# An mLSTM-like scan and two feed-forward layers: last columns on VectorE, tile 1 turned into three banks, h split in the value's PSUM bank

### Which function is being tuned?

```python
for t in range(S):                                   # S = 768, per batch and head
    m_new = np.maximum(f_gate[:, :, t] + m, i_gate[:, :, t])
    f_stab = np.exp(f_gate[:, :, t] + m - m_new)
    i_stab = np.exp(i_gate[:, :, t] - m_new)
    C = f_stab * C + i_stab * outer(vt, kt)          # 40 x 40
    n = f_stab * n + i_stab * kt
    y[:, :, t] = sigmoid(o) * (C @ qt) / np.maximum(np.abs(n . qt), 1.0)
...
xn = x / rms * rms_g                                 # 1536 x 320
g = xn @ w_gate                                      # 320 x 1536
h = g * sigmoid(g) * (xn @ w_val)
x = h @ w_out                                        # 1536 x 320
...
h = x @ w_in                                         # 320 x 2048
out = np.maximum(0.01 * h, h) @ w_out                # 2048 x 320
```

### Which lines change?

- ScalarE no longer keeps the last columns of the decays of tiles 0 and 1; VectorE copies them in halves, each ahead of the product that overwrites it.
- Tile 1 is turned (transposed) into three banks, two full parts and the odd one, and each part is released by itself. ScalarE reads one of them into `x_hi`, VectorE the other, and the first gate product waits for each part on its own.
- Layer one's h is written into the value's PSUM bank instead of an SBUF buffer, and `high1` and `low1` read it there. The next value product therefore waits until `low1` is done, where it waited for `hidden1`.
- In some steps the order changes on VectorE (h before the end of a tile, the second half of the scores behind the split) and on ScalarE (the square and the weight copy behind the high part).
- In the gates' first columns the scan of sums goes ahead of a subtraction.

```diff
+        def main_ps(n, k):
+            return (turned_ps(n), turns[0])[k][:, 0:P] if n == 1 else turned_ps(n)[:, k * P:(k + 1) * P]
...
+        def h_first(s):
+            return beside(s - 1)["S"] and beside(s - 1)["O"]
...
             def keep_last(n):
                 act.wait_ge(decay_done, 2 * n + 2)
-                if n >= FIRST:
-                    act.wait_ge(kw_done, n - 1)
+                act.wait_ge(kw_done, n - 1)
...
             def x_high(n):
+                tok = slice(n * P, (n + 1) * P)
+                if n == 1:
+                    act.wait_ge(consts_in, 16)
+                    act.wait_ge(t_part, 1)
+                    nc.scalar.activation(x_hi[:, 0, tok], main_ps(n, 0), ACT.Copy, scale=rms_sb[:, 0:1])\
+                        .then_inc(xhi_part[0], 1)
                 act.wait_ge(t_done, n + 1)
...
-                nc.scalar.activation(h_hi[:, r, cols], hid[:, r, 0:width(s)], ACT.Copy).then_inc(hi_done, 1)
+                nc.scalar.activation(h_hi[:, r, cols], value_ps[:, 0:width(s)], ACT.Copy).then_inc(hi_done, 1)
...
             for n in range(FIRST):
                 for z in range(2):
                     decay(n, z)
-                keep_last(n)
...
-                if EARLY_W + s - 1 < NF1:
+                weights_last = work["T"] or work["O"] and beside(s)["S"]
+                if EARLY_W + s - 1 < NF1 and not weights_last:
                     hi_weights(EARLY_W + s - 1)
...
-                for n in work["O"]:
+                for n in work["O"] if not h_first(s) else ():
                     square(n)
                 for n in work["T"]:
                     x_high(n)
                 high1(s) if s < STEPS1 else high2(s, s % RING)
+                if h_first(s):
+                    for n in work["O"]:
+                        square(n)
+                if EARLY_W + s - 1 < NF1 and weights_last:
+                    hi_weights(EARLY_W + s - 1)
...
-            nc.vector.memset(fg[:, 0:1], 0.0)
-            then(nc.vector.tensor_tensor(ig[:, now], ig[:, now], stab[:, now], ALU.subtract))
+            then(nc.vector.memset(fg[:, 0:1], 0.0))
             nc.vector.tensor_tensor_scan(acum[:, now], restart[:, now], fg[:, now], 0.0, ALU.mult, ALU.add)\
                 .then_inc(a_done, 1)
+            then(nc.vector.tensor_tensor(ig[:, now], ig[:, now], stab[:, now], ALU.subtract))
...
-                dve.wait_ge(last_done, n + 1)
+                if n < FIRST:
+                    dve.wait_ge(decay_done, 2 * n + z + 1)
+                    w = expo[:, n, :].rearrange("p (h t) -> p h t", h=H)[:, z::2, P - 1:P]
+                    nc.vector.tensor_copy(last_decay[:, n, z::2].unsqueeze(2), w).then_inc(first_kept, 1)
+                    dve.wait_ge(first_kept, 2 * n + z + 1)
+                else:
+                    dve.wait_ge(last_done, n - FIRST + 1)
...
                 for k in range(2):
-                    ins = nc.vector.tensor_scalar(x_hi[:, k, 0:P], turned_ps(0)[:, k * P:(k + 1) * P],
-                                                  rms_sb[:, k:k + 1], None, ALU.mult)
-                ins.then_inc(xhi_part, 1)
+                    nc.vector.tensor_scalar(x_hi[:, k, 0:P], main_ps(0, k), rms_sb[:, k:k + 1], None, ALU.mult)\
+                        .then_inc(xhi_part[k], 1)
+                dve.wait_ge(t_part, 2)
+                nc.vector.tensor_scalar(x_hi[:, 1, P:2 * P], main_ps(1, 1), rms_sb[:, 1:2], None, ALU.mult)\
+                    .then_inc(xhi_part[1], 1)
...
-                nc.vector.scalar_tensor_tensor(out=hid[:, s % 2, 0:n], in0=act_buf[:, s % 2, 0:n], scalar=0.5,
+                nc.vector.scalar_tensor_tensor(out=value_ps[:, 0:n], in0=act_buf[:, s % 2, 0:n], scalar=0.5,
                                                in1=value_ps[:, 0:n], op0=ALU.mult, op1=ALU.mult)\
                     .then_inc(hid_done, 1)
...
-                nc.vector.tensor_tensor(h_lo[:, r, cols], hid[:, r, 0:width(s)],
+                nc.vector.tensor_tensor(h_lo[:, r, cols], value_ps[:, 0:width(s)],
                                         h_hi[:, r, cols].bitcast(F32), ALU.subtract).then_inc(h_done, 1)
...
                     gated(s, width(s))
+                if h_first(s):
+                    hidden1(s, width(s))
                 for n in work["O"]:
                     finish(n)
-                for n in work["S"]:
+                for n in work["S"] if not h_first(s) else ():
                     scores(n, 1)
                 for n in work["R"]:
                     from_state(n)
-                if s < STEPS1:
+                if s == STEPS1:
+                    hidden2(s, s % RING)
+                elif not h_first(s):
                     hidden1(s, width(s))
-                else:
-                    hidden2(s, s % RING)
                 for n in work["R"]:
                     update_state(n)
+                if s == STEPS1:
+                    low2(s, s % RING)
+                else:
+                    x_first = beside(s)["R"] or s + 1 < STEPS1 and STEPS[s + 1][2] == 0
+                    if not x_first:
+                        low1(s)
                 for n in work["T"]:
                     x_low(n)
-                low1(s) if s < STEPS1 else low2(s, s % RING)
+                if s < STEPS1 and x_first:
+                    low1(s)
+                for n in work["S"] if h_first(s) else ():
+                    scores(n, 1)
...
             def value(s):
-                pe.wait_ge(hid_done, after(s - 1))
+                if s > 0:
+                    pe.wait_ge(h_done, s)
...
                 if s == STEPS1:
                     pe.wait_ge(gate_used, s)
+                elif s == STEPS1 + 1:
+                    pe.wait_ge(h_done, STEPS1)
```

More of the change, by code:

```diff
@@ L245, in build @@
         p_done = sem("p_done")
+        first_kept = sem("first_kept")
         last_done = sem("last_done")
@@ L260, in build @@
         first_xhi = sem("first_xhi")
-        xhi_part = sem("xhi_part")
+        t_part = sem("t_part")
+        xhi_part = [sem(f"xhi_part{k}") for k in range(2)]
         xlo_part = sem("xlo_part")
@@ L447, in weigh_keys @@
             def weigh_keys(n):
-                pool.wait_ge(last_done, n + 1)
+                if n < FIRST:
+                    pool.wait_ge(first_kept, 2 * n + 2)
+                else:
+                    pool.wait_ge(last_done, n - FIRST + 1)
                 pool.wait_ge(tok_in[n % 2], 16 * (n // 2 + 1))
@@ L572, in x_high @@
             def x_high(n):
-                act.wait_ge(t_done, n + 1)
+                tok = slice(n * P, (n + 1) * P)
                 if n == 1:
                     act.wait_ge(consts_in, 16)
[L576 to L580, removed]
-                    ins.then_inc(xhi_part, 1)
+                    act.wait_ge(t_part, 1)
+                    nc.scalar.activation(x_hi[:, 0, tok], main_ps(n, 0), ACT.Copy, scale=rms_sb[:, 0:1])\
+                        .then_inc(xhi_part[0], 1)
+                act.wait_ge(t_done, n + 1)
+                for k in range(2) if n > 1 else ():
+                    nc.scalar.activation(x_hi[:, k, tok], main_ps(n, k), ACT.Copy, scale=rms_sb[:, k:k + 1])
                 nc.scalar.activation(x_odd[0:ODD, tok], odd_ps(n), ACT.Copy,
@@ L840, in x_low_main @@
             def x_low_main(n):
-                if n == 1:
-                    dve.wait_ge(xhi_part, FIRST)
-                elif n:
+                if n < FIRST:
+                    for k in range(2):
+                        dve.wait_ge(xhi_part[k], n + 1)
+                else:
                     dve.wait_ge(xhi_done, n)
-                else:
-                    dve.wait_ge(first_xhi, 1)
                 tok = slice(n * P, (n + 1) * P)
@@ L849, in x_low_main @@
                     ins = nc.vector.scalar_tensor_tensor(
-                        out=x_lo[:, k, tok], in0=turned_ps(n)[:, k * P:(k + 1) * P],
+                        out=x_lo[:, k, tok], in0=main_ps(n, k),
                         scalar=rms_sb[:, k:k + 1], in1=x_hi[:, k, tok].bitcast(F32),
@@ L858, in x_low_odd @@
                     dve.wait_ge(xhi_done, n)
+                else:
+                    dve.wait_ge(first_xhi, 1)
                 tok = slice(n * P, (n + 1) * P)
@@ L1094, in turn @@
                 for k in range(2):
-                    nc.tensor.transpose(turned_ps(n)[:, k * P:(k + 1) * P], x[:, k * P:(k + 1) * P], ident_sb)
+                    ins = nc.tensor.transpose(main_ps(n, k), x[:, k * P:(k + 1) * P], ident_sb)
+                    if n == 1:
+                        ins.then_inc(t_part, 1)
                 nc.tensor.transpose(odd_ps(n), x[:, 2 * P:DM], ident_sb).then_inc(t_done, 1)
@@ L1107, in in_product @@
                 for j, (lhs, rhs) in enumerate(xs):
-                    if tiles and j == 0:
-                        pe.wait_ge(xhi_part, tiles)
+                    if tiles and j in (0, 2):
+                        pe.wait_ge(xhi_part[j // 2], tiles)
                     elif tiles and j == 4:
```

### What did one profiled run look like?

How to read it: one execution, slowest core, us unless ns; L and a number is a source line. 1 busy time by engine, 2 the same in 40 slices (tenths; PEclk the granted TensorE clock), 3 DMA queues, 4 the chain that set the end, 5 groups by cost and what they waited for, 6 DMA issues and landing times.

```text
span 442.7 us, 8225 instructions
## 1 busy us (share of the span) xinstructions
PE 430.6 (97%) x3237; PEld 376.7 (85%) x3237; DVE 235.0 (53%) x435; ACT 195.3 (44%) x431; POOL 93.7 (21%) x98
## 2 busy tenths in 40 slices
PE   6889999999999999999999999999999999999997
PEld 5788889999788888878888888998999999999996
DVE  8677767666566556555533335354333334533544
ACT  4776774555353525234333226544343343333332
POOL 2896862221102111001333103440000000000000
PEclk9999999999999999999999999999999999999999
DMA  7786633321304220000222101300000000000101
GB/s 219 274 283 221 208 125 116 102 82 73 123 0 124 81 96 0 1 1 7 91 67 65 34 1 34 113 18 1 0 1 0 1 1 1 28 32 0 61 0 59
DMA packets 10692, 30.42 MB, mean 69 GB/s; under 512 B 1296, under 2 KB 3264, under 8 KB 10656
## 3 DMA queue, kind: packets, MB, share of 16 engines
q1 hardware_dynamic: 10656, 29.92, 20.8%
HBM read 27.90 MB, written 2.01 MB: 68 GB/s over the span
## 4 chain that ended last, share of the span: by engine, by line
PE 84%; POOL 5%; issue 5%; ACT 3%; DVE 3%; DMA 1%; POOLq 0%; DVEq 0%; ACTq 0%
PE gate_ps L1115 23%; PE value_ps L1115 23%; PE out_ps L1152 9%; PE out_ps L1188 9%; PE turn_ps L1188 6%; POOL w_sb L468 3%; PE out_ps L1156 3%; PE c_ps L1188 3%; PE turn_ps L1082 2%; PE turn_ps L1043 2%; PE turn_ps L1060 1%; ACT expo L539 1%; POOL w_sb L470 1%; DMA y_acc<-in_first_gates 1%; PE c_ps L1072 1%
## 5 line engine op out<-in xcount | busy, mean ns | idle before, releaser
L1115 PE MATMUL gate_ps<-x_hi,w_sb 128*128 128x512 f32 (+1 forms) x280 | 68.8, 367 | 2.9 <-DVE act_buf L873 1.8
L1115 PE MATMUL value_ps<-x_hi,w_sb 128*128 128x512 f32 (+1 forms) x280 | 68.7, 367 | 0.0
L1115 PEld LDWEIGHTS gate_ps<-x_hi,w_sb 128*128 128x128 f32 x280 | 47.2, 190 | 11.9 <-issue 2.7
L1115 PEld LDWEIGHTS value_ps<-x_hi,w_sb 128*128 128x128 f32 x280 | 47.5, 190 | 7.4 <-DVE hid L879 0.6
L616 ACT ACTIVATE h_hi<-hid 128x512 fp32r<-128x512 f32 (+1 forms) x46 | 24.7, 536 | 60.7 <-DVE hid L879 60.5
L898 DVE TENSOR_TENSOR h_lo<-hid,h_hi 128x512 fp32r<-128x512 f32 x48 | 33.2, 692 | 33.7 <-ACT h_hi L621 33.7
L873 DVE SCALAR_TENSOR_TENSOR act_buf<-act_buf,gate_ps 128x512 f32<-128x512 f32 (+1 forms) x46 | 26.0, 566 | 43.6 <-ACT act_buf L602 43.6
L1152 PE MATMUL out_ps<-h_hi,w_sb 128*128 128x512 f32 (+1 forms) x184 | 48.2, 348 | 0.0
L893 DVE TENSOR_TENSOR h_lo<-hid,h_hi 128x512 fp32r<-128x512 f32 (+1 forms) x46 | 37.0, 805 | 20.4 <-ACT h_hi L616 20.1
L621 ACT ACTIVATE h_hi<-hid 128x512 fp32r<-128x512 f32 x48 | 30.3, 632 | 37.6 <-DVE hid L886 36.6
L602 ACT ACTIVATE act_buf<-gate_ps 128x512 f32<-128x512 f32 (+1 forms) x46 | 23.1, 501 | 48.4 <-PE gate_ps L1115 48.3
(11 more groups left out here) (150 smaller groups left out, 797.5 us busy)
## 6 DMA issues: line engine op xcount, KB each, us to landing
raw<-in_w SPq DMA_DIRECT2D x12, 544.0 KB, 4.3
att_sb<-in_tok SPq DMA_DIRECT2D x12, 484.0 KB, 4.8
raw<-in_w SPq DMA_DIRECT2D x16, 352.0 KB, 2.9
expo<-decay_scratch SPq DMA_DIRECT2D x10, 512.0 KB, 5.6
att_sb<-in_qk SPq DMA_DIRECT2D x24, 160.0 KB
out_y<-y_acc SPq DMA_DIRECT2D x12, 160.0 KB, 1.9
consts_sb<-in_consts SPq DMA_DIRECT2D x1, 129.5 KB, 2.4
y_acc<-in_first_gates SPq DMA_DIRECT2D x1, 112.0 KB, 2.5
```

What stands on the lines that cost most here:

```text
L1115: last = nc.tensor.matmul(ps[:, 0:n], lhs, rhs, start=(j == 0), stop=(j == len(xs) - 1))
```

### How long did it take before?

| | |
|---|---|
| time, median of 3 runs | 444.95 us (443.91 to 446.01) |
| profiled execution, its own time | 444.44 us |
| its span | 442.7 us |
| TensorE (PE) matmuls busy | 430.6 us, 97% |
| VectorE (DVE) busy | 235.0 us, 53% |
| ScalarE (ACT) busy | 195.3 us, 44% |
| GpSimd (POOL) busy | 93.7 us, 21% |

### Faster or slower?

Run time stayed within half a per cent, down by 0.41%.

The changed kernel takes 442.58 us (median of 7 runs, 442.0 to 443.37) beside 444.55 us for the kernel before; the ratio is 0.9959, 95% interval 0.9949 to 0.9970. It is faster by 0.41%, 1.8 us by the ratio.

The account below looks back on a forecast made before the run. TensorE was taken to set the time, busy 430.6 of 442.7 us. Gains of 0.3 (head), 0.3 (first steps) and 1.0 us (later narrow steps) summed to 1.6 us less, so 443.3 us; range 441.7 to 445.2 us.

Parts of the forecast that it names:

- A gain can only come from TensorE's gaps in the head and the first steps: Whole kernel: TensorE, busy 430.6 of 442.7 us, sets the time; layer two, untouched by the change, has almost no gap.
- The split of h took 2.21 us because of GpSimd; from the bank it takes 0.4 us: First steps of layer one: VectorE no longer waits for GpSimd's 2.41 us operation; the split takes about 0.4 us.
- The value's bank is free later, so step 1 gives most of its microsecond back; 0.3 us is left: Layer one, step 1: bank free only at about 26.7 us, where its next product began at 25.74; 0.3 us gained.
- The head gains 0.3 us: Head: at most 0.4 us from VectorE's copies, 0.81 us x_hi wait removed, fifth gate product waits for x_lo; net 0.3 us.
- Of some 2.5 us of later gaps, 1.0 us is won: Later narrow steps of layer one: gaps of 0.2 to 0.65 us each; with the reordering, 1.0 us of them is won.
- The strongest way to be slower: the value product waits for the split in each narrow step: 20 narrow steps: ScalarE's 1.1 us weight copy precedes its part; 0.2 us a step lost, 447.3 us; slower had 0.09.

### Why was the prediction right on the time, and in which steps not?

The forecast was 443.3 us, 1.6 us less than 444.95, in a range of 441.7 to 445.2 us. Measured were 442.58 us beside 444.55. The main cause of the gain is that VectorE's split of h no longer waits for GpSimd, together with an order that brings that split early enough for the value product that now waits for it. Alone, the first gains nothing and the second costs: h in the value's bank alone gave a ratio of 1.0006 [0.9996, 1.0015], the new order alone 1.0019 [1.0010, 1.0028], the two together 0.9945 [0.9931, 0.9958].

**"A gain can only come from TensorE's gaps in the head and the first steps": right.** TensorE's busy time is 430.6 us before and 430.5 after, its waits from 20 to 110 us are 3.8 and 1.5 us, and from step 13 on the two traces run 1.8 us apart to the end.

**"The split of h took 2.21 us because of GpSimd; from the bank it takes 0.4 us": right.** Before, narrow splits took 2.21, 2.67 and 2.40 us where GpSimd was at work on weights and 1.29, 1.05 and 1.06 us where it was at work on the decay table. They took 0.42 to 0.43 us where it was idle or on an operation of one column (128x1). The prediction said that the long split ended as GpSimd's operation ended; it ended 0.28 us later (28.49 against 28.21 us), and the other held-up splits named here ended 0.27 or 0.28 us behind a GpSimd operation too. Read from the value's bank, each of the changed kernel's ten up to 61 us took 0.42 us, beside the same work of GpSimd. The order alone, with h in SBUF, kept splits of 2.20, 2.38 and 2.39 us. The Trainium skill, in "SBUF — State Buffer", section "Who interferes with whom", says that a VectorE operation with two SBUF inputs contends with a GpSimd operation that reads SBUF, that the ports they share are an exclusive lock, and that with at most one SBUF input there is no contention outside the two-port modes, which `tensor_tensor` does not have. The traces agree, with both times above.

**"The value's bank is free later, so step 1 gives most of its microsecond back; 0.3 us is left": right.** With the bank alone the gate product of step 2 started 0.25 us earlier than before, with bank and order 0.27 us. In the changed kernel it started 0.38 us later. With the copies of the last columns back on ScalarE it started 0.10 us earlier, so the copies account for 0.48 us.

**"The head gains 0.3 us": wrong, it costs 0.3 us.** This is the step that failed. Bank and order without the head's changes run 2.15 us ahead of the kernel before at the value product of step 23, the changed kernel 1.83. With h in the bank and the old order the head's changes cost 0.25 us there, with the new order and h in SBUF 0.41 us; in all three pairs the ratio with them is higher, by 0.0011 to 0.0014. Two things were misjudged. VectorE's copies of the last columns were taken as free. The last of them, 4 values in each partition, took 0.87 us and ended 0.04 us after a GpSimd operation (11.89 to 13.43 us), while the first took 0.13 us; behind it the second tile's scores and products came late, at 14.33 instead of 14.01 us. With the copies back on ScalarE the products started at 13.84 us and the kernel took 442.08 us beside 444.54, ratio 0.9941 [0.9928, 0.9954]; the traces put that 0.39 us ahead of the changed kernel. By where it ended it is the same wait as in the splits; the prediction had named it there and not looked for it in the new copies. The other point: turning tile 1 into three banks let the first gate product start earlier: in the changed kernel at 21.00 us, before at 21.31. But the matmuls behind its first four waited for VectorE's low parts (done at 22.27 us) and started at 22.33 us, before at 22.30. The prediction said that they would wait, yet kept a remainder of 0.3 us; with the copies on ScalarE the banks and the earlier scan leave 0.07 us.

**"Of some 2.5 us of later gaps, 1.0 us is won": right in kind, too small.** Between the gate product of step 2 and step 23, bank and order won 1.88 us (0.27 to 2.15). The prediction counted gaps that stood behind VectorE one by one and halved them. It did not say what the order does: with the bank alone nearly the same waits left, and 2.3 us came back in four value products (0.41, 0.41, 0.56 and 0.90 us), a wait for the split that the bank brings. With the order ScalarE's high part stands ahead of its 1.1 us weight copy and VectorE's split ahead of other work, and 1.9 us stay won.

The errors of -0.6 us (the head) and +0.9 us (the later gaps) nearly cancelled, so the time came out closer than the steps were: that part is luck.

**"The strongest way to be slower: the value product waits for the split in each narrow step": a real wait, and the order is what prevents it.** The changed kernel with the old order took 445.25 us beside 444.37, ratio 1.0020 [1.0011, 1.0029], with 2.6 us of such waits in five steps. It was in few steps rather than in twenty, and the two wide products between values did leave ample time later: no wait for the split shows after step 12.

Not settled: which of the reordered pieces (the weight copy behind the high part, h ahead of the end of a tile, the split ahead of x_lo) carries how much; they were only tried together. The head's cost is 0.25 to 0.41 us in the traces, one execution of each kernel, and 0.5 to 0.6 us in the timed runs, whose intervals overlap pair by pair; where the rest of it would lie is open.

### What carries over to other kernels?

Look for VectorE operations whose duration varies and whose end falls just behind the end of a GpSimd operation (here 0.28 us behind it for 256 columns, 0.04 us for four). Size is no protection: a copy of four columns was held up like a large split. For the split the remedy was to let one operand come from PSUM, for the copy to leave it on ScalarE. An in-place result in PSUM holds the bank for longer, so price the next product's wait for it, and move what feeds its release to the front of the queues of the other engines; test the two parts alone as well as together, since here neither gained anything without the other. Where an engine gets a small new operation, check what GpSimd does at that moment.

### What did the runs show of the hardware that was not expected?

- A VectorE copy of 128x4 values between two SBUF tensors took 0.87 us beside a GpSimd operation that touched 16 partitions only, and 0.13 us without one. The Trainium skill, in "SBUF — State Buffer", section "Who interferes with whom", counts copies among the VectorE operations that can contend with GpSimd, when their operands allow a two-port mode. That this copy was held up agrees with it; no run here shows which mode it ran in.
- A split that was waiting did not always come next. In the changed kernel with h in SBUF it was started at 37.06 us beside a GpSimd operation that ended at 37.28; two further GpSimd operations, from 37.23 and 37.51 us, ran at their usual length first, and the split ended at 40.23 us, 0.28 us behind the second. In the kernel before, the split at 26.28 us went ahead of the next GpSimd operation instead, which took 0.52 us where it mostly takes 0.32.
- TensorE's clock in the head differed between executions and moved little. With the bank alone the granted clock was 0.50, the level of 1.2 GHz, from 20 to 26 us; with bank and order it was 1.00. TensorE had been idle for 0.81 us ahead of the first gate product in both; ahead of 18.6 us it had been idle for 1.20 us with the bank alone and for 0.24 us with bank and order. Yet the value product of step 1 started at 26.52 and 26.46 us, just behind the split of h (26.47 and 26.40 us). Of 23 timed runs of the kernel before, 8 had a mean clock of 0.992 and took 444.33 us in the mean, the 15 others 444.37 us. The recorded clock does not tell all: in the kernel before and in the changed one it reads 1.00 from 20 to 24 us, but the first gate product's four matmuls on x_hi took 1.19 us there, as at 0.50, and 0.71 us with bank and order.

```profile
20.00:26.00 6.00, 5.19 (x25) 4.92 (x24) 4.12 (x13) 5.23 (x14) 5.46 (x6) 0.50 0.93 322
```

(The bank alone: the stretch, its length, busy us of PE, PEld, DVE, ACT and POOL, granted clock, share of the DMA engines, GB/s.)
